# Eight column-normalisation rounds placed differently between the matrix products, and two reorderings beside them

### What does this kernel compute?

```python
def _moe2_ref(x, w_gate, w1, w2):
    N, D = x.shape                      # 2304, 512
    E = w_gate.shape[1]                 # 8 experts, hidden size 1024
    logits = x @ w_gate
    logits = logits - logits.max()
    P = np.exp(logits)
    for _ in range(8):
        P /= P.sum(1, keepdims=True) + 1e-09
        P /= P.sum(0, keepdims=True) + 1e-09
        P *= N / E
    out = np.zeros((N, D), dtype=np.float32)
    for e in range(E):
        h = np.maximum(x @ w1[e], 0.0)
        ye = h @ w2[e]
        out += P[:, e:e + 1] * ye
    return out.astype(np.float32)
```

### Which lines change?

In the first expert the eight rounds lie at other places: before, products 1 and 4 of pairs 1 and 2, then the ends of pairs 3 to 6; after, the end of pair 1, products 2 and 4 of pair 2, then the ends of pairs 3 to 7. (Pairs count from 0; the sums of an end round are taken at that pair's product 2.) One pair more is therefore added unscaled, and ScalarE scales 16 tiles in place of 14, at other pairs. In pair 0 of the first expert ScalarE takes half 0 of the next pair's first layer before it splits sums 2 and 3 of its own pair, and VectorE forms the next pair's sums at products 1 to 4 in place of 2 to 5, so the numbers that the waits count to are changed. In all experts but the first and the last, `g_products` moves from ahead of product 3 of pair 2 to the start of pair 3, ahead of `hidden`.

```diff
--- before.py
+++ after.py
@@ -133,18 +133,19 @@
     DOUBLE = (B11, B21, T1)
     assert MADE_ORDER[-1] == T3
 
-    FIRST_MADE = (2, 6, 8, 7)
-    FIRST_PLAIN_READ, FIRST_HALF_READ = (4, 7), (5, 8)
+    SUM_MADE = [(2, 6, 8, 7), (3, 4, 8, 7)] + [(5, 6, 8, 7)] * (TP * EXPERTS)
+    PLAIN_READ = [(4, 7), (5, 7)] + [(3, 7)] * (TP * EXPERTS)
+    HALF_READ = [(5, 8), (6, 8)] + [(4, 8)] * (TP * EXPERTS)
     PHASE = 112
     GATES_AT, MAX_AT, SHARE_AT = (0, 2), (0, 2), (0, 4)
-    ROUND_AT = [(1, 1), (1, 4), (2, 1), (2, 4)]
-    END_ROUNDS = (3, 4, 5, 6)
-    SUMS_AT = ROUND_AT + [(p, S1) for p in END_ROUNDS]
+    ROUND_AT = [(2, 2), (2, 4)]
+    END_ROUNDS = (1, 3, 4, 5, 6, 7)
+    SUMS_AT = sorted(ROUND_AT + [(p, S1) for p in END_ROUNDS])
     assert all(k in FRESH for _, k in [GATES_AT, MAX_AT, SHARE_AT] + SUMS_AT)
     assert len(SUMS_AT) == SINKHORN_ROUNDS
     UNSCALED = END_ROUNDS[-1] + 1
 
-    SCALED_IN = {(0, 7): (0, 4), (1, 0): (4, 7), (1, 1): (7, 10), (1, 2): (10, 12), (1, 3): (12, 14)}
+    SCALED_IN = {(0, 8): (0, 2), (1, 0): (2, 5), (1, 1): (5, 8), (1, 2): (8, 11), (1, 3): (11, 14), (1, 4): (14, 16)}
     assert max(b for _, b in SCALED_IN.values()) == 2 * UNSCALED
 
     def bank_of(p, at):
@@ -947,7 +948,7 @@
                             pe.wait_ge(a11_lo_ready, 2 * n + s - 1)
                         else:
                             pe.wait_ge(a2_lo_ready, 2 * n + s - 1)
-                            pe.wait_ge(s_sum_ready, 8 * n + 4 * s - 4 if n > 1 else FIRST_HALF_READ[s])
+                            pe.wait_ge(s_sum_ready, 8 * (n - 1) + HALF_READ[n - 1][s])
                     for j in range(2):
                         last = pe.matmul(bank[b][:, j * 2 * P:(j + 1) * 2 * P], g_stack[parity][:, (f + j) * P:(f + j + 1) * P],
                                          c_stack[:, 2 * p * P:2 * (p + 1) * P], start=True, stop=True)
@@ -1044,14 +1045,14 @@
                     ahead = not (last and p == TP - 1)
                     e1, p1, parity1, n1, before = next_pair(e, p, parity, first)
                     for at, k in enumerate(products_of(p)):
+                        if not last and (p, at) == ((G_TILE_PAIR, 3) if first else (G_TILE_PAIR + 1, 0)):
+                            pe.wait_ge(g_lo_ready, GROUPS * e + GROUPS)
+                            g_products(e + 1)
                         if first and p == 0 and at in (2, 3):
                             hidden(e1, p1, parity1, at - 2, n1, before)
                         if ahead and at == 0 and not (first and p == 0):
                             for s in range(2):
                                 hidden(e1, p1, parity1, s, n1, before)
-                        if not last and (p, at) == (G_TILE_PAIR, 3):
-                            pe.wait_ge(g_lo_ready, GROUPS * e + GROUPS)
-                            g_products(e + 1)
                         product(e, p, at, k, parity, first)
 
             over_experts(pe, expert)
@@ -1137,7 +1138,7 @@
                 if before > 1:
                     act.wait_ge(product_ready, PRODUCTS * (n - 2) + A22 + 1)
                 if before:
-                    act.wait_ge(s_sum_ready, 8 * n + 4 * s - 8 + 3 if n > 1 else FIRST_PLAIN_READ[s])
+                    act.wait_ge(s_sum_ready, 8 * (n - 1) + PLAIN_READ[n - 1][s])
                 act.activation(a2[:, slot, 0, blocks_f, :, :].rearrange("p f t c -> p (f t c)"), bank[4 + 2 * s][:, :], ACT.Relu)
                 act.activation(a_plain[:, s, 0, :, :], second_half(s)[:, :, 1, :], ACT.Relu).then_inc(a2_copied, 1)
                 act.wait_ge(h_ready, 4 * n + 2 * s + 2)
@@ -1149,7 +1150,7 @@
             def sum_hi(n, i, before):
 
 
-                act.wait_ge(s_sum_ready, 8 * n + 4 + (1, 2, 4, 3)[i] if n else FIRST_MADE[i])
+                act.wait_ge(s_sum_ready, 8 * n + SUM_MADE[n][i])
                 if before:
                     act.wait_ge(product_ready, PRODUCTS * (n - 1) + (S1, S2, S4, S3)[i] + 1)
                 act.activation(s_split[:, i, 0, :, :], s_sum[:, i, :, :], ACT.Copy).then_inc(s_hi_ready, 1)
@@ -1195,7 +1196,7 @@
                 act.wait_ge(h_ready, 2 + s + 1)
                 act.activation(a2[:, 0, 0, 2 * s:2 * s + 2, :, :].rearrange("p f t c -> p (f t c)"), bank[4 + 2 * s][:, :], ACT.Relu)
                 act.activation(a_plain[:, s, 0, :, :], second_half(s)[:, :, 1, :], ACT.Relu).then_inc(a2_copied, 1)
-            for i in range(4):
+            for i in range(2):
                 sum_hi(0, i, 0)
 
             def scale_acc(tiles):
@@ -1213,6 +1214,9 @@
                     crunch = p == TP - 1
                     scaled = list(range(*SCALED_IN.get((e, p), (0, 0))))
                     relu_halves(n1, (parity1 + p1) % 2, 0, before)
+                    if first and p == 0:
+                        sum_hi(0, 2, 0)
+                        sum_hi(0, 3, 0)
                     if not last and p == W2_TILE_PAIR:
                         act.wait_ge(w2_loaded, 16 * e + 16)
                         weight_hi(e + 1, 1 - parity, B11, w2_rows)
@@ -1521,7 +1525,7 @@
                                          op0=ALU.max, op1=ALU.add).then_inc(s_sum_ready, 1)
                 if before:
                     a2_low(n, slot, s)
-                dve.wait_ge(s_sum_ready, 8 * n + 4 * s + 1)
+                dve.wait_ge(s_sum_ready, 8 * n + (2 if n == 1 else 4) * s + 1)
                 dve.scalar_tensor_tensor(out=s_sum[:, 1, blocks_f, :], in0=first_half(s)[:, :, 0, :], scalar=0.0, in1=s_sum[:, 0, blocks_f, :],
                                          op0=ALU.max, op1=ALU.subtract).then_inc(s_sum_ready, 1)
 
@@ -1533,7 +1537,7 @@
                     dve.wait_ge(s_lo_ready, 4 * n)
                 dve.scalar_tensor_tensor(out=s_sum[:, 3, blocks_f, :], in0=first_half(s)[:, :, 1, :], scalar=0.0, in1=a_plain[:, s, 1, :, :],
                                          op0=ALU.max, op1=ALU.subtract).then_inc(s_sum_ready, 1)
-                dve.wait_ge(s_sum_ready, 8 * n + 4 * s + 2)
+                dve.wait_ge(s_sum_ready, 8 * n + (2 if n == 1 else 4) * s + 2)
                 dve.scalar_tensor_tensor(out=s_sum[:, 2, blocks_f, :], in0=second_half(s)[:, :, 0, :], scalar=0.0, in1=s_sum[:, 1, blocks_f, :],
                                          op0=ALU.max, op1=ALU.add).then_inc(s_sum_ready, 1)
                 if before:
@@ -1672,11 +1676,16 @@
                         add_product(e, p, at, k, parity, first)
                         if first and k == S3:
                             round_at_end(p)
-                        late = 2 if first and p == 0 else 0
-                        if ahead and at - late in (0, 2):
-                            sums_first(n1, (parity1 + p1) % 2, (at - late) // 2, before)
-                        if ahead and at - late in (1, 3):
-                            sums_second(n1, (parity1 + p1) % 2, (at - late) // 2, before)
+                        if first and p == 0:
+                            if at in (1, 2):
+                                sums_first(n1, (parity1 + p1) % 2, at - 1, before)
+                            if at in (3, 4):
+                                sums_second(n1, (parity1 + p1) % 2, at - 3, before)
+                        elif ahead:
+                            if at in (0, 2):
+                                sums_first(n1, (parity1 + p1) % 2, at // 2, before)
+                            if at in (1, 3):
+                                sums_second(n1, (parity1 + p1) % 2, at // 2, before)
                         if not last and at == 5 and STACK_TILE_PAIR <= p < STACK_TILE_PAIR + GROUPS:
                             g_lo(e + 1, 1 - parity, p - STACK_TILE_PAIR)
                         if not last and (p, at) == (GATE_TILE_PAIR, 5):
```

### What did one profiled run look like?

The page is one execution under the profiler, slowest core; times in us unless marked ns, Lnnn a source line. Parts: engine busy times, 40 slices in busy tenths (PEclk is TensorE's granted clock), DMA queues, the critical chain, the costliest instruction groups (busy, mean ns, idle before and its releaser), DMA issues.

```text
span 967.5 us, 25658 instructions
## 1 busy us (share of the span) xinstructions
PE 946.7 (98%) x9736; PEld 889.8 (92%) x9736; DVE 728.2 (75%) x2023; ACT 563.8 (58%) x1372; POOL 617.1 (64%) x570
## 2 busy tenths in 40 slices
PE   6999999999999999999999999999999999999998
PEld 5777765699999999999999999999999999999998
DVE  7777856588977787778777877787678767876775
ACT  5776633455677666556655665566556655665452
POOL 5554420245977497749774977497749774978453
PEclk9999999999999999999999999999999999999999
DMA  6788789602002200220022002200220022001111
GB/s 206 251 286 298 252 308 396 260 1 88 1 2 88 88 1 1 89 88 2 1 89 88 2 1 88 88 2 1 88 88 2 1 88 88 1 1 45 45 45 66
DMA packets 36969, 87.71 MB, mean 91 GB/s; under 512 B 3056, under 2 KB 3056, under 8 KB 36848
## 3 DMA queue, kind: packets, MB, share of 16 engines
q1 hardware_dynamic: 36848, 86.07, 24.5%
HBM read 81.35 MB, written 4.72 MB: 89 GB/s over the span
## 4 chain that ended last, share of the span: by engine, by line
PE 88%; ACT 4%; DVE 3%; issue 2%; DMA 2%; POOL 2%; SPq 0%; ACTq 0%; DVEq 0%
PE bank L998 23%; PE bank L1000 23%; PE bank L1002 23%; PE bank L952 7%; PE bank L879 2%; PE bank L668 2%; ACT scores L1067 2%; PE bank L716 1%; PE bank L935 1%; PE bank L657 1%; DMA raw<-big_w_in 1%; PE bank L701 1%; PE bank L726 1%; POOL t_split L587 1%; PE bank L742 1%
## 5 line engine op out<-in xcount | busy, mean ns | idle before, releaser
L582 POOL TENSOR_TENSOR s_split<-s_sum,s_split 128x512 fp32r<-128x512 f32 x288 | 367.5, 1296 | 183.1 <-ACT s_split L1155 180.1
L1656 DVE SCALAR_TENSOR_TENSOR acc<-bank,gate_now,acc 128x256 f32<-128x256 f32 x441 | 222.7, 515 | 143.9 <-PE bank L1002 143.1
L1155 ACT ACTIVATE s_split<-s_sum 128x512 fp32r<-128x512 f32 x288 | 182.0, 632 | 247.5 <-DVE s_sum L1520 129.8
L998 PE MATMUL bank<-t_split,s_split 128*128 128x256 f32 x1008 | 280.6, 278 | 0.1
L1002 PE MATMUL bank<-t_split,s_split 128*128 128x256 f32 x1008 | 278.7, 277 | 0.0
L1000 PE MATMUL bank<-t_split,s_split 128*128 128x256 f32 x1008 | 278.7, 276 | 0.0
L998 PEld LDWEIGHTS bank<-t_split,s_split 128*128 128x128 f32 x1008 | 189.2, 188 | 3.6 <-issue 2.7
L1002 PEld LDWEIGHTS bank<-t_split,s_split 128*128 128x128 f32 x1008 | 189.5, 188 | 0.0
L1000 PEld LDWEIGHTS bank<-t_split,s_split 128*128 128x128 f32 x1008 | 189.3, 188 | 0.0
L998 PE MATMUL bank<-t_split,a 128*128 128x256 f32 x576 | 160.4, 278 | 0.6 <-DVE acc L1650 0.6
L1000 PE MATMUL bank<-t_split,a 128*128 128x256 f32 x576 | 159.5, 277 | 0.0
(11 more groups left out here) (231 smaller groups left out, 1989.8 us busy)
## 6 DMA issues: line engine op xcount, KB each, us to landing
raw<-big_w_in SPq DMA_DIRECT2D x14, 2048.0 KB, 8.0
mid_raw<-slot_w_in SPq DMA_DIRECT2D x8, 1024.0 KB, 8.0
early_raw<-slot_w_in SPq DMA_DIRECT2D x8, 1024.0 KB, 9.3
ring_raw<-slot_w_in SPq DMA_DIRECT2D x7, 1024.0 KB, 6.1
late_raw<-slot_w_in SPq DMA_DIRECT2D x6, 1024.0 KB, 8.1
q_ring<-q_tiles SPq DMA_DIRECT2D x18, 256.0 KB, 5.6
k_ring<-k_tiles SPq DMA_DIRECT2D x18, 256.0 KB, 5.7
out_rows<-acc SPq DMA_DIRECT2D x18, 256.0 KB, 2.0
```

Of the source, the lines that this page charges most:

```text
L582: pool.tensor_tensor(s_split[:, i, 1, :, :], s_sum[:, i, :, :], s_split[:, i, 0, :, :].bitcast(F32), ALU.subtract)\
L998: pe.matmul(to, left[:, 0, f, :], t_place(parity, k, 0)[:, f, :], start=(f == 0 and k in FRESH), stop=False, skip_group_check=k not in FRESH)
L1155: act.activation(s_split[:, i, 0, :, :], s_sum[:, i, :, :], ACT.Copy).then_inc(s_hi_ready, 1)
L1656: done = dve.scalar_tensor_tensor(out=to, in0=got, scalar=gate, in1=to, op0=ALU.mult, op1=ALU.add)
```

### What were the times without the change?

| | |
|---|---|
| time, median of 3 runs | 968.34 us (967.91 to 968.35) |
| profiled execution, own time | 969.32 us |
| its span | 967.5 us |
| TensorE busy | 946.7 us (98%) |
| VectorE busy | 728.2 us (75%) |
| ScalarE busy | 563.8 us (58%) |
| GpSimd busy | 617.1 us (64%) |
| chain that ended last, TensorE's share | 88% |
| granted clock of TensorE, mean | 1.0 |

### What was expected?

TensorE was taken to bound the kernel. A net gain of about 1.0 us from stops in the first expert and about 1.1 us from the moved slot products in six experts gave 966.3 us, range 965.0 to 968.0.

### Faster or slower?

New time over old: 0.9976, so close to no change.

The kernel with the change takes 966.36 us (median of 12 runs, 965.17 to 968.37), the kernel before, run beside it, 968.93 us (12 runs, 967.49 to 970.92). The ratio is 0.9976 with a 95% interval of 0.9968 to 0.9984: faster by 0.24%, about 2.3 us. The profiled executions differ by 2.8 us (spans of 964.7 and 967.5 us).

The account below looks back on a forecast made before the run.

Parts of the forecast that it names:

- only stops of TensorE count: Whole kernel: the change can save only stops of TensorE; effects on the other three engines stay hidden unless they make one.
- TensorE stops for others only in the first expert: Mixture: TensorE starts a matmul about every 0.114 us and stops for other engines only in the first expert.
- The rounds: First expert: stops worth 1.40 us go, ready gate sums costing 0.44 us come; net gain about 1.0 us.
- The gate sums at product 4 of pair 1: First expert, pair 1: taking away these gate sums saves at least 0.22 us.
- the wait ahead of pair 2: First expert, before product 0 of pair 2: TensorE idles 0.65 us until VectorE has added a product; the change removes this.
- 0.53: First expert, product 1 of pair 1: the gate sums cost 0.53 us beyond two usual distances; the change removes this.
- 0.44: First expert, pairs 1 and 7: the change adds gate sums with ready input, costing 0.44 us together.
- the room for two rounds in pair 2: First expert, pair 2: VectorE has two rounds left there, and the slot products give it 1.9 us of room.
- The slot products: Second to seventh expert, pair 2: 47 distances shorten by 0.004 us each, 0.19 us an expert, about 1.1 us for six.
- the doubt: Pair 2 behind the slot products: slow distances may come from something else, such as the next weights' load; then no gain.
- The way to the other side: First expert: TensorE waits at pair 0's product 4 and pair 2's product 5, about 1.5 us each; some 969.5 us; slower 0.06.

### Why was the prediction right?

The change was forecast at 966.3 us (965.0 to 968.0) and took 966.36 us, 0.24% faster than before (ratio 0.9976, 0.9968 to 0.9984). The main cause: TensorE, busy 98% of the time, lost less time between its matmuls. By the trace it won 1.36 us in pairs 1, 2 and 7 of the first expert by the new places of the eight rounds, and 1.3 us in six experts by the new place of the slot products (`g_products`): ahead of the first layer (`hidden`) of pair 3, no longer in the middle of pair 2. With either part alone the kernel gained as well, at ratios of 0.9984 (0.9973 to 0.9994) and 0.9983 (0.9973 to 0.9993), and each part alone gave its own pairs' lengths within 0.01 us. The new order on ScalarE and VectorE in pair 0 brought nothing that the trace shows: with the rounds moved and that order left as it was, pairs 0, 1 and 2 were as long as with the whole change.

Point by point:

- That only stops of TensorE count held: ScalarE is busy for 2.4 us more and GpSimd for 0.9 us more, and neither makes a stop of TensorE that the trace shows. That TensorE stops for others only in the first expert did not hold. In the kernel before, pair 0 takes 10.59 to 10.89 us in the other seven experts, the undisturbed pairs 10.51. With the rest of the seventh weight block made by GpSimd in three pieces in place of two, pair 0 took 10.51 us from the third expert on, so that block is what TensorE waited for.
- The rounds were forecast at a net gain of 1.0 us and gave 1.36. Two terms were sized too low. The gate sums at product 4 of pair 1 were put at the price of sums whose input is ready, at least 0.22 us; they cost 0.38 (205.80 to 206.41 us, less two distances, each from one matmul's start to the next one's, of 0.1135 us). And the wait ahead of pair 2 was put at the 0.65 us of idle time that its row shows; the first product started 1.76 us behind the start of `hidden` in place of 0.96, and the distance to the matmul behind it was 0.22 us in place of 0.12, so 0.90 us was lost. 0.53 + 0.38 + 0.90 - 0.44 = 1.37 us.
- That the slot products give VectorE the room for two rounds in pair 2 of the first expert was named rightly. With the slot products taken out of pair 2 of the first expert, TensorE stops 1.28 us for the second round's column sums; with the first round at product 1 in place of 2 it stops 0.45 us and pair 2 takes 13.83 in place of 13.08 us. So both placements are needed by the trace, though neither difference can be told from the times (ratios 0.9978 and 0.9975).
- The slot products were forecast at 0.19 us in each of six experts, 1.1 us, with the doubt that the long matmul distances behind them (0.118 in place of 0.1133 us) might come from the load of the next weights. They gave 0.22 us each. The doubt was settled: with the load held back to pair 3 the long distances stayed in pair 2, and pair 3, under a load of 294 GB/s, had the short ones. After the change the load again runs under fast products.
- The forecast did not say why the start of a pair should be free of the long distances. What the runs show is where they come in the second to seventh expert: slot products with products directly on both sides make the rest of the pair slow, 0.33 us when the slot products stand ahead of product 1, 0.22 ahead of product 3, 0.06 ahead of product 6. With the first layer on either side, ahead or behind, the distances are short; two matmuls with the first layer's operands are enough, one gate-like matmul directly behind is not, though the gate sums one product later, in the first expert, did end the slow distances. What it is in TensorE that makes the difference stays open. The rule does not cover all of the first expert, where 0.118 us comes without slot products: in two kernels whose TensorE instructions are the same there, 34 distances behind the gate sums at product 4 of pair 1 took 3.86 us in the one and 4.00 in the other. So the same order can run at either pace.
- The way to the other side, a wait in pair 0 for the largest logit and one for the rounds in pair 2, did not come: the profile lists no wait, and pair 0 took 12.19 us, against 12.35 before. That pair has two lengths that follow no edit: 12.32 to 12.35 us in the profiles of the kernel before and of three variants, 12.18 to 12.21 us in those of the change and of eight variants. They are the two paces again: among the last 36 matmuls of that pair, 34 distances take 4.00 us before (194.84 to 198.84) and 3.88 with the change (195.13 to 199.01). The reordering of ScalarE and VectorE in pair 0, alone, left TensorE's time from the first product to the last matmul as it was (777.38 and 777.42 us). It timed at a ratio of 0.9989 (0.9981 to 0.9998); whether that small gain is real stays open, since the trace shows it only ahead of the changed code.
- Not foreseen: 0.26 us in the last expert's first pair, far from the edit. The change gives ScalarE two instructions more in the second expert. Adding two idle ones there to the kernel before, with nothing else changed, took that pair from 10.89 to 10.63 us as well, and a ScalarE copy that had started 0.28 us late started on time. So the rounds are not needed for it; it hangs on what ScalarE's stream holds hundreds of microseconds before, whether on the number of instructions is not shown. The Trainium skill's page "Runtime: NRT & Kernel Launch", section "Instruction fetch mechanics", describes instructions as fetched ahead in blocks of a fixed size; no run here shows that a block's border falls on that copy.

Together: the two sizes were too low by 0.4 and 0.2 us, the last expert added 0.26 and the faster pace in pair 0 of the first 0.16, and the opening, which the change does not touch, was 0.32 us longer in the profile: 2.8 us in place of the 2.1 that was forecast. That the time was met within 0.1 us is luck. The forecast took 2.1 us off a median of 968.34 us, of 3 runs; over 12 runs the kernel before took 968.93, so a starting point 0.6 us too low made up for a gain 0.5 us too small. The times of a kernel scatter by 3 us from run to run. The mechanisms, the stops that went and the slow stretch that went, are what the traces bear out.

### What carries over to other kernels?

When the bounding engine is at 98%, read its timeline by the distance from start to start, not by durations: the waits, the 0.22 us around each pair of gate sums, and a stretch where every distance is 4% longer are then all visible, and a change of 0.2% can be summed before it is made. A wait shows there too when the profile lists none: 0.12 us in pair 0 of most experts here. Put work of another kind beside work of its neighbours' kind that is already there (here beside the first layer), and leave it inside a stage only where another engine needs the time. Look next for the small waits that recur in every stage: making GpSimd's last block in three pieces in place of two took 0.13 us off pair 0 in six experts and 0.21 in one, 1.0 us by the trace; giving a piece to VectorE, with two SBUF inputs beside a busy GpSimd, took 0.12 us off it in five experts and 0.28 in one, but cost 3.4 us in the last, and the times ran from 963.5 to 976.9 us.

### What did the runs show of the hardware?

- The same products, at a granted clock of 1.00, start every 0.1133 us or every 0.118 us, steadily for up to 72 matmuls. Behind slot products (16 matmuls of 128x32 by 128x256) in the middle of a pair it was 0.118 us in the six experts of the kernel before, and 0.1133 with matmuls of the first layer's operands on either side. In the first expert the same order of instructions ran at either pace, 0.1135 and 0.1176 us. A load at 294 GB/s does not change it; gate sums of 8 columns ended it in one place and did not in another.
- A VectorE subtraction of 128x256 with both inputs in SBUF took 0.42 to 0.52 us in six experts, and 4.13 us in one, where it ended 0.3 us behind three GpSimd subtractions (3.71 us together). In the six, the GpSimd instruction begun inside it took 1.47 to 1.52 us in place of 1.30.
- With two more instructions (and their waits) in ScalarE's stream in the second expert, a delay of 0.28 us of one instruction of the last expert, some 500 us later, was gone.
- In one profile half the clock (1.2 GHz) was granted from 175 to 180 us and again for part of 189 to 192 us, the first time after TensorE had been busy for 2.75 of 5 us, the second after 4 us of being busy throughout; the pair in which the second fell took 13.44 us, where the other kernels' profiles have 12.18 to 12.35.
